# Loads of q and k with two tokens to a partition, a second pair of score banks, and a new order for the first tiles

## The chip, the cores and the metric

The kernel runs on one core of one Trainium2 chip. The metric is the device time of one execution in microseconds (us). Before the change the median of three runs is 902.49 us (900.86 to 902.79).

## The reference, cut to what matters

Three stages, all fp32. `attention` works on chunks of 32 tokens; each chunk sees 16 tokens to its left, 8 to its right and 8 memory tokens, so 64 keys. Its output goes through a SoLU layer with a normalisation, and that through a gated layer.

```python
# q, k, v: (4, 8, 768, 64); mem_k, mem_v: (4, 8, 8, 64)
for c in range(nc):                                    # 24 chunks of 32 tokens
    k_full = concat([mem_k, k[:, :, c*32-16 : c*32+40]])
    scores = matmul(q_c, k_full.T) / sqrt(64)
    a = exp(scores - max(scores)); a = a / (sum(a) + 1e-9)
    out[:, :, c*32:(c+1)*32] = matmul(a, v_full)
x = out.transpose(0, 2, 1, 3).reshape(3072, 512)
h = x @ w_in                                           # 512 -> 1024
ln = layernorm(h * softmax(h)) * g_ln
x = ln @ w_out                                         # 1024 -> 512
h = x @ moe2_w_in                                      # 512 -> 2048
out = (h * clip(h + 3, 0, 6) / 6) @ moe2_w_out         # 2048 -> 512
```

## The kernel before, in words

Tokens of a batch are worked in 8 tiles of 96 (TQ), three chunks each; a tile's keys are a window of 128 rows (NK): 120 tokens and 8 memory rows at rows 56 to 63. There are 32 tiles n in 4 batches. After attention the tokens go in blocks of 128 through the first layer (`hidden`, L1114 in the first batch and L1099 later), and the whole second layer follows from about 320 us on in products of 2x2 Strassen type (L1147, then L1408).

The change touches only the first batch (tiles 0 to 7) and the four tiles of the last batch that are transposed and copied in the first batch already ("ahead" tiles e = 0 to 3). The steps of one tile are these. SyncE issues the loads (`load_q` L475, `load_rows` L422, `load_memory` L426): one token lies on one partition, with its 8 heads of 64 numbers, 256 bytes each; a tile of keys takes four loads, since the window is cut and rearranged, and two more for the memory and the rows before the start. ScalarE issues those of tile 0's first half of keys. TensorE transposes q (`turn_q`, four transposes of 96x128) and k (`turn_k`, four of 128x128) through an identity (L991). ScalarE copies them out of PSUM (`copy_q` L1442, `copy_k` L1447). TensorE makes the scores (`scores`, L1044, 24 small matmuls in 48 records) into banks 0 and 1. VectorE takes the row maxima (`max_half`, L1786), ScalarE the exponentials (`exp_half`, four heads to a half, L1497), VectorE the sums and their reciprocals (`den_half` L1796, `rec_half` L1801) and scales (`scale_half`, L1806). TensorE transposes the probabilities (`turn_half`, L1052), ScalarE copies them (`copy_half`, L1472), TensorE multiplies with v (`attend`, L1073), ScalarE rounds (`high_x`, L1507) and VectorE makes the remainder (`low_x`, L1771). `hidden_part(m, x)` then makes a quarter of a block's first layer (six matmuls); it needs both `low_x` of its tiles and `low_weights(p)` on VectorE (L1771), whose upper part GpSimd casts (L718) as the weights arrive.

Every engine has its own program for the first batch, a list of such steps written out by hand (`first_batch` of each engine, L1177 for TensorE, and those of ScalarE, VectorE and SyncE). TensorE's has fillers, `keep_busy(times)` (L1175): `times` fp32 matmuls of 128x128x128 on the identity, into bank 7. The order of a list is kept; semaphores alone release steps. Since all scores go to the same two banks, `scores(n)` waits until both halves of `exp` of tile n-1 are done (`sexp_done`).

The ahead tiles are turned in bank 7 (`turn_ahead_q`, `turn_ahead_k`, also L991, into `q_ahead` and `k_ahead`).

Of the kernel before, what the change touches and what calls it, by code (L numbers as in the profile page):

```python
# [18 lines left out]
def attention_solu_hardswish(  # L19
# [59 lines left out]
    AHEAD = 4  # L79
    PIECES = 4  # L80
# [8 lines left out]
    with ExitStack() as ctx:  # L89
# [28 lines left out]
        q_raw = at("q_raw", 184, [TQ, 2, H, D], F32)  # L118
        k_raw = at("k_raw", 188, [P, 2, H, D], F32)
# [50 lines left out]
        score_ps = banks[0:TQ, 0:2, :].rearrange("p b (h n) -> p (b h) n", n=NK)  # L170
        turn_ps = [banks[:, 2, :], banks[:, 3, :]]
# [52 lines left out]
        score_cleared = sem("score_cleared")  # L224
# [135 lines left out]
        IDENT_READY, THREE_READY, HALF_READY = 2, 3, 4  # L360


# [6 lines left out]
        def raw_count(e):  # L369
            return 16 * (PIECES * (e // 2 + 1) + e // 2 + 2)  # L370

# [5 lines left out]
        def k_loads(n):  # L377
            if is_ahead(n):
                return 1
            return PIECES if is_joined(n) else window_loads(n // TILES, n % TILES)  # L380

# [45 lines left out]

        def load_before_start(queue, dst, src, here):
            queue.dma_start(dst[0:LEFT, 0], src[0, :, 0:LEFT, :].rearrange("h s d -> s h d")).then_inc(here[0], 16)
# [29 lines left out]
        def _(sp):  # L459
# [6 lines left out]
            def load_q(b, t):  # L466
# [5 lines left out]
                if is_ahead(n):  # L472
                    sp.dma_start(q_back[t % 2][:, :, :], q_dram[n - NA + AHEAD]).then_inc(q_in_here[t % 2], 16)
                    return
                sp.dma_start(q_in[:, t % 2], q[b, :, TQ * t:TQ * (t + 1), :].rearrange("h s d -> s h d")  # L475
                             ).then_inc(q_in_here[t % 2], 16)

            def load_k(b, t):
# [5 lines left out]
                if is_ahead(n):  # L484
                    sp.dma_start(k_back[t % 2][:, :, :], k_dram[n - NA + AHEAD]).then_inc(k_in_here[t % 2], 16)
                    return
                if is_joined(n):
# [4 lines left out]
            def load_ahead_q(e):  # L492
                t = ahead_tile(e)
                sp.wait_ge(w_lo_done, 2)
                if e >= 2:
                    sp.wait_ge(ahead_turned, 2 * e - 3)
                sp.dma_start(q_raw[:, e % 2], q[B - 1, :, TQ * t:TQ * (t + 1), :].rearrange("h s d -> s h d")
                             ).then_inc(raw_here[e % 2], 16)

            def load_ahead_k(e):  # L500
# [3 lines left out]
                load_rows(sp, k_raw, k, raw_here, B - 1, ahead_tile(e))  # L504
                if e < 2:
                    load_memory(sp, k_raw, mem_k, raw_here, B - 1, e)
# [6 lines left out]
            def first_batch():  # L513
                load_q(0, 0)
                load_rows(sp, k_in, k, k_in_here, 0, 0, (2, 3))
# [471 lines left out]
        def _(pe):  # L987
# [7 lines left out]

            def turn_q(t, ps):
                pe.wait_ge(q_in_here[t % 2], 16 * (t // 2 + 1))
                turn(ps, q_in[:, t % 2], TQ)

            def turn_k(t, ps):  # L1000
                pe.wait_ge(k_in_here[t % 2], kv_here(0, t))
                turn(ps, k_in[:, t % 2], NK)

            def turn_ahead_q(e):
                pe.wait_ge(raw_here[e % 2], raw_count(e))
                turn(ahead_ps, q_raw[:, e % 2], TQ, ahead_turned)

            def turn_ahead_k(e):
                turn(ahead_ps, k_raw[:, e % 2], NK, ahead_turned)
# [17 lines left out]
            def scores(n, very_first):  # L1027
# [7 lines left out]
                if very_first:  # L1035
                    pe.wait_ge(score_cleared, 2)
                else:
                    pe.wait_ge(sexp_done, 2 * n)
                for x in range(HB):
                    for c in range(TQ // CHUNK):  # L1040
                        rows = slice(CHUNK * c, CHUNK * (c + 1))
                        for e in range(2):
                            r = slice(D * e, D * e + D)
                            mm = pe.matmul(chunk_cols(score_ps[rows, HB * e + x, :], c), q_of[r, x, rows],  # L1044
# [126 lines left out]
            def keep_busy(times):  # L1171


                for _ in range(times):
                    pe.matmul(banks[:, 7, 0:P], ident[:, :], ident[:, :], start=True, stop=True)  # L1175

            def first_batch():  # L1177
                pe.wait_ge(fixed_ready, IDENT_READY)
                keep_busy(8)
# [4 lines left out]
                scores(0, True)  # L1184
# [12 lines left out]
                scores(2, False)  # L1197
# [3 lines left out]
                keep_busy(4)  # L1201
# [3 lines left out]
                keep_busy(2)  # L1205
                pe.wait_ge(prob_copied, 2)
                turn_half(1, 1)
                keep_busy(2)
# [21 lines left out]
                scores(4, False)  # L1230
# [15 lines left out]
                scores(5, False)  # L1246
# [25 lines left out]
                scores(6, False)  # L1272
# [21 lines left out]
                scores(7, False)  # L1294
# [11 lines left out]
            def batch(b, last=False, start=0):  # L1306
                for kk in range(start, TILES):
# [16 lines left out]
                    if w["own"]:  # L1324
                        scores(n, False)
# [113 lines left out]
        def _(act):  # L1439
            def copy_q(n, ps):  # L1440
                act.wait_ge(qk_turned, 2 * n + 1)
                nc.scalar.mul(q_t[:, :, :], ps[0][:, 0:KD * TQ], SCALE).then_inc(qk_copied, 1)  # L1442

            def copy_k(n, ps):
                act.wait_ge(qk_turned, 2 * n + 2)
                if not is_joined(n):
# [11 lines left out]
            def copy_ahead_q(e):  # L1458
                act.wait_ge(ahead_turned, 2 * e + 1)
                nc.scalar.mul(q_ahead[:, e], ahead_ps[:, 0:KD * TQ], SCALE).then_inc(ahead_copied, 1)  # L1460

            def copy_ahead_k(e):
                act.wait_ge(ahead_turned, 2 * e + 2)
                nc.scalar.copy(k_ahead[e][:, :, :], ahead_ps[:, 0:KD * NK]).then_inc(ahead_copied, 1)
# [25 lines left out]
            def exp_half(n, half):  # L1490
# [5 lines left out]
                for h in range(HB * half, HB * (half + 1)):  # L1496
                    last = nc.scalar.activation(prob[n % 2][:, h, :], score_ps[:, h, :], ACT.Exp, bias=smax[:, h:h + 1],  # L1497
# [70 lines left out]
            def first_batch():  # L1568
                load_rows(act, k_in, k, k_in_here, 0, 0, (0, 1))
                load_memory(act, k_in, mem_k, k_in_here, 0, 0)  # L1570
                load_before_start(act, k_in, k, k_in_here)
# [639 lines left out]
```

## Time and profile before

| | us |
|---|---|
| median of 3 runs | 902.49 (900.86 to 902.79) |
| the profiled execution's own time | 903.32 |
| its span | 901.5 |
| TensorE busy in the span | 876.4 |
| VectorE, ScalarE, GpSimd busy | 646.7, 460.5, 263.8 |

The profile is a record of one execution. Its times are counted from the span's start. Each engine's busy time is the union of its instructions; what stands behind an instruction's idle time is the engine or transfer that released it. TensorE has two rows, PE for matmuls (whose ends are modelled, and run over into the next) and PEld for weight loads. The granted clock is a share of TensorE's full speed. An fp32 matmul that is not a transpose leaves two records.

### The profile page before, as it was taken

To read this page: it belongs to the slowest core of one execution; us is meant where nothing else is said; L and a number is where in the kernel's file an instruction comes from. 1 tells how busy PE (TensorE), PEld (TensorE's weight loads), DVE (VectorE), ACT (ScalarE), POOL (GpSimd) and SP (SyncE) were. 2 spreads that over 40 slices of the span, in tenths; PEclk is the share of its full clock that TensorE was granted. 3 is DMA by queue.
4 is the path that set the end of the run, shared out by engine and by line. 5 is a ranking of instruction groups with operands and counts; after the bars stand their busy time and mean duration, and the time that the engine had idled before them with its cause. 6 is when DMAs were issued, how large, how long until landed. Compare 5 with 4: busy or idle time off the path is not lost.

```text
span 901.5 us, 18748 instructions
## 1 busy us (share of the span) xinstructions
PE 876.4 (97%) x7170; PEld 792.1 (88%) x7170; DVE 646.7 (72%) x1054; ACT 460.5 (51%) x1129; POOL 263.8 (29%) x308
## 2 busy tenths in 40 slices
PE   6899999999999999999999999999999999999998
PEld 5778988898888989899888888888799999999998
DVE  4768768787666778857685545554898887979784
ACT  5667555656565554537674555545754333333331
POOL 2474355465241453550122333223510000000000
PEclk8999999999999999999999999999999999999999
DMA  9965265554644474477733333333996434354341
GB/s 194 192 147 159 73 181 162 178 173 135 176 131 133 121 231 149 155 262 286 268 114 138 129 118 129 136 140 109 352 371 237 151 102 157 96 162 140 118 141 47
DMA packets 143496, 148.56 MB, mean 165 GB/s; under 512 B 91194, under 2 KB 102970, under 8 KB 142394
## 3 DMA queue, kind: packets, MB, share of 16 engines
q1 hardware_dynamic: 130272, 102.12, 37.3%
q0 software_dynamic: 7920, 38.94, 12.5%
q10 hardware_dynamic: 5226, 6.44, 2.2%
q8 instruction: 52, 0.85, 0.4%
q14 instruction: 26, 0.21, 0.1%
HBM read 89.92 MB, written 57.54 MB: 164 GB/s over the span
## 4 chain that ended last, share of the span: by engine, by line
PE 83%; DMA 5%; DVE 5%; ACT 3%; POOL 2%; issue 1%; SPq 1%; ACTq 0%; POOLq 0%; DVEq 0%
PE banks L1408 25%; PE banks L1147 25%; PE banks L1099 20%; PE banks L1114 3%; PE banks L1073 3%; PE banks L1044 2%; PE banks L991 2%; PE banks L1052 2%; PE banks L1090 2%; ACT prob L1497 1%; DMA xs_raw<-x_scratch 1%; POOL x_mix L897 1%; DMA x_mix<-x_scratch 1%; DMA x_mix_scratch<-x_mix 1%; DVE prob L1806 1%
## 5 line engine op out<-in xcount | busy, mean ns | idle before, releaser
L1408 PE MATMUL banks<-vs,gs 128*128 128x256 f32 x2016 | 242.8, 283 | 0.9 <-DMA vs<-v_split_scratch 0.8
L1408 PEld LDWEIGHTS banks<-vs,gs 128*128 128x128 f32 x2016 | 242.2, 192 | 1.6 <-DVE gs L1771 1.1
L1147 PE MATMUL banks<-xs,ws 128*128 128x512 f32 x1008 | 230.6, 390 | 0.5 <-ACT part L1550 0.2
L1147 PEld LDWEIGHTS banks<-xs,ws 128*128 128x128 f32 x1008 | 188.2, 188 | 41.6 <-issue 1.9
L1728 ACT CAST gs<-gs_raw 128x1792 fp32r<-128x1792 f32 x48 | 81.4, 1697 | 124.0 <-DVE gs_raw L2104 124.0
L1099 PE MATMUL banks<-y_t,w_out 128*128 128x384 f32 x768 | 141.1, 338 | 0.0
L1099 PEld LDWEIGHTS banks<-y_t,w_out 128*128 128x128 f32 x768 | 133.1, 188 | 0.8
L1099 PE MATMUL banks<-w_in,x_t 128*128 128x512 f32 x480 | 114.8, 395 | 1.1 <-DVE solu L1853 1.1
L1099 PEld LDWEIGHTS banks<-w_in,x_t 128*128 128x128 f32 x480 | 88.7, 188 | 19.9 <-DVE solu L1853 1.3
L2104 DVE TENSOR_TENSOR gs_raw<-gs_raw 128x256 f32<-128x256 f32 x192 | 82.2, 429 | 31.8 <-DMA gs_raw<-g_scratch 26.7
L1771 DVE TENSOR_TENSOR gs<-gs_raw,gs 128x1792 fp32r<-128x1792 f32 (+2 forms) x50 | 97.5, 1953 | 0.0
L1566 ACT ACTIVATE relu<-part,small 128x512 f32<-128x512 f32 x72 | 52.2, 724 | 86.1 <-DVE part L1895 86.0
L1497 ACT ACTIVATE prob<-banks,small 96x128 f32<-96x128 f32 x256 | 89.6, 370 | 9.3 <-DVE small L1786 9.3
L1904 DVE SCALAR_TENSOR_TENSOR part<-relu,part 128x512 f32<-128x512 f32 x72 | 53.7, 745 | 44.4 <-ACT relu L1566 44.4
L1895 DVE TENSOR_TENSOR part<-part,banks 128x512 f32<-128x512 f32 x72 | 49.4, 686 | 43.4 <-PE banks L1147 43.1
L1806 DVE TENSOR_TENSOR prob<-prob,small 96x512 f32<-96x512 f32 x64 | 56.3, 879 | 1.9
L941 POOL TENSOR_TENSOR ws<-ws_raw,ws 128x256 fp32r<-128x256 f32 x42 | 34.6, 835 | 74.1 <-ACT ws L1529 74.1
L1472 ACT COPY prob_t<-banks 128x384 f32<-128x384 f32 x64 | 28.3, 482 | 53.3 <-PE banks L1052 49.4
L1497 ACT ACTIVATION_READ_ACCUMULATOR prob<-banks,small 96x1 f32 x256 | 53.6, 209 | 0.0
L1839 DVE TENSOR_REDUCE small<-banks 128x1 f32<-128x1024 f32 x24 | 29.3, 1221 | 26.2 <-PE banks L1099 18.0
L1550 ACT COPY part<-banks 128x512 f32<-128x512 f32 x72 | 41.7, 579 | 12.1 <-PE banks L1147 11.0
L1786 DVE TENSOR_REDUCE small<-banks 96x4 f32<-96x512 f32 x64 | 42.1, 681 | 7.6 <-PE banks L1044 6.4
(104 smaller groups left out, 1012.7 us busy)
## 6 DMA issues: line engine op xcount, KB each, us to landing
g_scratch<-part SPq DMA_DIRECT2D x96, 256.0 KB, 2.0
gs_raw<-g_scratch SPq DMA_DIRECT2D x45, 512.0 KB, 4.0
x_scratch<-x_out ACTq DMA_DIRECT2D x32, 192.0 KB, 3.8
out_dram<-o_stage SPq DMA_DIRECT2D x11, 512.0 KB, 5.7
q_in<-in_q_dram SPq DMA_DIRECT2D x28, 192.0 KB, 3.0
v_split_scratch<-v_split POOLq DMA_DIRECT2D x3, 1792.0 KB, 7.6
ws<-w_split_scratch SPq DMA_DIRECT2D x21, 256.0 KB, 6.2
vs<-v_split_scratch SPq DMA_DIRECT2D x3, 1792.0 KB, 10.2
```

Of the source, the lines that this page charges most:

```text
L1099: mm = pe.matmul(psum, stationary(a, kc), moving(m, kc), start=(x == 0), stop=(x == len(passes) - 1))
L1147: mm = pe.matmul(ps, ws[:, W_OF[i], a, kc, :], xs[g][X_OF[i]][:, m, kc, :], start=(fresh and x == 0), stop=(x == len(passes) - 1), skip_gr ...
L1408: mm = pe.matmul(m_ps[i][:, s, :], gs[x][:, a, G_OF[i], s * P:(s + 1) * P], vs[p][:, m, V_OF[i], :], start=(p == 0 and s == 0 and y == 0), ...
L1497: last = nc.scalar.activation(prob[n % 2][:, h, :], score_ps[:, h, :], ACT.Exp, bias=smax[:, h:h + 1], accum_out=ssum[:, h:h + 1])
L1566: nc.scalar.activation(relu[r][:, :], src, ACT.Relu, bias=three).then_inc(relu_done[kind], 1)
L1728: nc.scalar.copy(gs[n % NGS][:, HI, :, :], gs_raw[n % NGS][:, :, :]).then_inc(gs_hi_done, 1)
L1771: return nc.vector.tensor_tensor(dst, src, hi.bitcast(F32), ALU.subtract)
L1786: nc.vector.tensor_reduce(smax[:, hs], score_ps[:, hs, :], AX_X, ALU.max, negate=True).then_inc(smax_done, 1)
L1806: nc.vector.tensor_tensor(prob[n % 2][:, hs, :], prob[n % 2][:, hs, :], srec[:, hs].unsqueeze(2).broadcast_to([TQ, HB, NK]), ALU.mult).the ...
L1895: nc.vector.tensor_tensor(part[e][:, :], part[e][:, :], ps, ALU.add).then_inc(sum_done[kind], 1)
L1904: nc.vector.scalar_tensor_tensor(out=part[e][:, :], in0=relu[r][:, :], scalar=6.0, in1=acc_ps[g] if kind == 21 else part[e][:, :], op0=ALU ...
L2104: nc.vector.tensor_tensor(gs_raw[x][:, to, :], gs_raw[x][:, a, :], gs_raw[x][:, b, :], op).then_inc(gt_done, 1)
```

## The change

In tiles 0 to 5 of the first batch, and in the four ahead tiles, q and k are loaded with two neighbouring tokens on one partition, so that each piece of memory read is 512 bytes. A q tile then lies on 48 partitions, a k tile on 64; tiles of even number use partitions 0 to 63, of odd number 64 to 127. A k tile takes two loads (and one for the memory in tiles 0, 1 and two ahead tiles) instead of four. Transposition is by `turn_pairs`: 16 matmuls of 64 columns of weights (one head, one token of the pair) by a moving identity of 48 columns, or for k by a permutation `order` of 64 columns, in place of four transposes. The copies on ScalarE put the tokens back in order by their access pattern. VectorE builds `order` at the start with eight small copies of the identity. Tiles 6 and 7 are loaded as before, into the same memory, behind a wait for tile 5's turns, and both get the memory rows of their own (one more load each).

The scores of tile 1 go to banks 6 and 7, which VectorE also clears at the start; `scores(1)` no longer waits for the exponentials of tile 0, and `scores(2)` waits for those of tile 0 instead of tile 1. The fillers are put in banks 5, 3 and 7. The four lists of the first batch are reordered in tiles 0 to 3.

```diff
+        second_score_ps = banks[0:TQ, 6:8, :].rearrange("p b (h n) -> p (b h) n", n=NK)
+        def load_pairs(queue, dst, src, here, s, at_pair):
+            pairs = slice(at_pair, at_pair + src.shape[1] // 2)
+            queue.dma_start(half_of(dst, s, pairs).rearrange("p h j d -> p h (j d)"),
+                            src.rearrange("h (p j) d -> p h (j d)", j=2)).then_inc(here[s], 16)
...
             def load_q / load_k:
+                if n < PAIRED: (PAIRED = 6)
+                    load_pairs(sp, q_two, ...) / load_key_pairs(sp, k_two, ...)
+                if n == PAIRED:
+                    sp.wait_ge(qk_turned, 2 * n - 1)      # load_k: 2 * n
...
+            def turn_pairs(ps, src, s, moving, turned=qk_turned):
+                width = moving.shape[1]
+                for h in range(H):
+                    rows = slice(D * (h % 2), D * (h % 2 + 1))
+                    for j in range(2):
+                        x = 2 * (h // 2) + j
+                        last = pe.matmul(ps[rows, x * width:(x + 1) * width],
+                                         half_of(src, s, slice(0, width))[:, h, j, :], moving,
+                                         start=True, stop=True, skip_group_check=True)
+                last.then_inc(turned, 1)
...
-                if very_first:
-                    pe.wait_ge(score_cleared, 2)
+                if n < 2:
+                    pe.wait_ge(fixed_by_dve, SCORES_CLEARED + 2 * n)
                 else:
-                    pe.wait_ge(sexp_done, 2 * n)
+                    pe.wait_ge(sexp_done, 2 if n == 2 else 2 * n)
...
             TensorE, first_batch:
                 turn_k(1, early_ps[1])
-                keep_busy(4)
-                scores(1, False)
+                keep_busy(4, 3)
                 pe.wait_ge(qk_copied, 3)
                 turn_q(2, early_ps[0])
-                keep_busy(2)
+                scores(1)
                 pe.wait_ge(qk_copied, 4)
                 turn_k(2, early_ps[1])
+                keep_busy(6, 3)
                 turn_half(0, 0)
...
                 turn_k(3, early_ps[1])
-                keep_busy(4)
+                pe.wait_ge(sexp_done, 4)
+                keep_busy(4, 7)
...
-                keep_busy(3)
-                scores(3, False)
-                pe.wait_ge(prob_copied, 3)
-                turn_half(2, 0)
+                keep_busy(3, 7)
                 pe.wait_ge(qk_copied, 7)
                 hidden_part(0, 0)
                 hidden_part(0, 1)
+                pe.wait_ge(prob_copied, 3)
+                turn_half(2, 0)
                 pe.wait_ge(qk_copied, 8)
+                scores(3)
                 hidden_part(0, 2)
...
             ScalarE, first_batch:
                 exp_half(0, 1)
+                act.wait_ge(scores_done, 4)
                 copy_q(2, early_ps)
                 copy_k(2, early_ps)
                 exp_half(1, 0)
+                copy_half(0, 0)
                 exp_half(1, 1)
-                copy_half(0, 0)
                 copy_half(0, 1)
...
                 copy_half(1, 0)
+                high_x(0, 0, 0)
                 copy_k(3, early_ps)
-                high_x(0, 0, 0)
+                copy_half(1, 1)
                 exp_half(2, 0)
-                copy_half(1, 1)
+                high_x(1, 1, 0)
                 exp_half(2, 1)
-                high_x(1, 1, 0)
                 copy_half(2, 0)
+                copy_half(2, 1)
                 exp_half(3, 0)
-                copy_half(2, 1)
                 exp_half(3, 1)
...
             VectorE, first_batch, after scale_half(1, 1) and max_half(2, 1):
                 low_x(0, 0, 0)
+                low_weights(1)
+                low_x(1, 1, 0)
+                low_weights(2)
                 den_half(2, 0)
                 rec_half(2, 0)
-                low_weights(2)
                 scale_half(2, 0)
-                low_x(1, 1, 0)
                 low_weights(3)
                 den_half(2, 1)
-                max_half(3, 0)
                 rec_half(2, 1)
                 scale_half(2, 1)
+                max_half(3, 0)
                 max_half(3, 1)
```

## Rows read from the trace of the kernel before

**Rows 1.** The page: TensorE, all engines' busy time and share of the span.
```profile
PE 876.4 (97%) x7170; PEld 792.1 (88%) x7170; DVE 646.7 (72%) x1054; ACT 460.5 (51%) x1129; POOL 263.8 (29%) x308
```
**Rows 2.** Stretches: length, busy time and instructions of each engine, granted clock, DMA share, GB/s.
```profile
10.00:11.00 1.00, 0.00 (x0) 0.00 (x0) 0.27 (x1) 1.00 (x8) 0.90 (x1) 1.00 1.26 164
...
14.00:15.00 1.00, 1.00 (x7) 1.00 (x6) 1.00 (x3) 0.40 (x1) 0.00 (x0) 0.50 1.04 208
...
54.00:55.00 1.00, 1.00 (x9) 0.86 (x5) 1.00 (x3) 0.75 (x5) 0.06 (x1) 0.50 0.73 169
...
80.00:120.00 40.00, 39.30 (x406) 35.66 (x404) 32.32 (x64) 25.06 (x100) 16.75 (x19) 1.00 0.41 101
```
**Rows 3.** The chain of waits up to 120 us: start, us, what.
```profile
2.08 4.31 DMA k_in<-in_k_dram
...
9.72 2.78 ACT prob L1497 x16
...
16.74 2.89 ACT prob L1497 x16
...
42.11 5.72 PE banks L1114 x24
...
71.02 0.33 PE banks L991 x4
...
72.77 0.44 PE banks L991 x4
...
84.96 0.67 PE banks L1044 x46
85.63 0.88 PE banks L1073 x16
```
**Rows 4.** Instructions in order of time, 5 to 31 us; idle time and releaser in brackets.
```profile
5.11 0.81 PE L991 MATMUL banks<-ident,q_in 96*128 96x96 f32 x4
...
7.13 0.59 ACT L1447 COPY k_t<-banks 128x512 f32<-128x512 f32 x1 [0.68 <-PE banks L991]
...
8.60 0.11 DVE L1782 MEMSET banks<- 32x64 f32 x1 [6.66 <-PE banks L1044]
...
8.93 1.06 PE L1175 MATMUL banks<-ident 128*128 128x128 f32 x8
...
13.83 0.69 DVE L1786 TENSOR_REDUCE small<-banks 96x4 f32<-96x512 f32 x1 [2.31 <-PE banks L1044]
...
25.45 1.04 POOL L718 CAST w_in<-w_later 128x1024 fp32r<-128x1024 f32 x1 [1.64 <-DMA w_later<-in_moe_w_in_dram]
...
30.19 1.22 DVE L1771 TENSOR_TENSOR w_in<-w_later,w_in 128x1024 fp32r<-128x1024 f32 x1
...
30.70 4.37 PE L1114 MATMUL banks<-w_in,x_t 128*128 128x512 f32 x18
```
**Rows 5.** The same view, 36 to 51 us.
```profile
36.85 1.22 DVE L1839 TENSOR_REDUCE small<-banks 128x1 f32<-128x1024 f32 x1 [2.64 <-PE banks L1114]
...
38.11 1.11 ACT L1512 ACTIVATE h_exp<-banks,small 128x1024 f32<-128x1024 f32 x1 [0.42 <-DVE small L1839]
...
50.98 1.61 SPq L422 DMA_DIRECT2D k_in<-in_k_dram  x4
```
**Rows 6.** Waits of TensorE from 45 to 165 us: total, times, longest.
```profile
PE banks L1052 <- DVE prob L1806: 3.0, 2, 1.8
PE banks L991 <- DVE y_t L1771: 1.0, 1, 1.0
PE banks L1114 <- DVE x_t L1771: 0.8, 1, 0.8
```
**Rows 7.** DMA queues, 0 to 60 us: packets, MB, share of 16 engines.
```profile
q1 hardware_dynamic: 26336, 6.47, 59.7%
q0 software_dynamic: 1184, 4.20, 25.2%
```

More of the change, by code:

```diff
@@ L117, in attention_solu_hardswish @@
         w_later = at("w_later", 112, [P, 6, PIECE], F32)
[L118 to L119 removed]
+        q_two = at("q_two", 136, [P, H, 2, D], F32)
+        k_two = at("k_two", 140, [P, H, 2, D], F32)
+        order = at("order", 162.5, [P, NK // 2], F32)
+        q_raw = at("q_raw", 184, [P, H, 2, D], F32)
+        k_raw = at("k_raw", 188, [P, H, 2, D], F32)
         q_ahead = at("q_ahead", 192, [P, AHEAD, KD, TQ], F32)
@@ L426, in load_memory, with half_of, load_key_pairs, load_memory_pairs @@
             queue.dma_start(dst[MEM, t % 2], mem[b].rearrange("h s d -> s h d")).then_inc(here[t % 2], 16)
+        def half_of(ap, s, pairs):
+            return ap[P // 2 * s + pairs.start:P // 2 * s + pairs.stop]
+        def load_pairs(queue, dst, src, here, s, at_pair):
+            pairs = slice(at_pair, at_pair + src.shape[1] // 2)
+            queue.dma_start(half_of(dst, s, pairs).rearrange("p h j d -> p h (j d)"),
+                            src.rearrange("h (p j) d -> p h (j d)", j=2)).then_inc(here[s], 16)
+        def load_key_pairs(queue, dst, here, b, t, pieces=(0, 1)):
+            first = TQ * t - LEFT
+            for x in pieces:
+                lo, hi = (max(0, -first), 56) if x == 0 else (56, min(WIN, S - first))
+                load_pairs(queue, dst, k[b, :, first + lo:first + hi, :], here, t % 2, (lo if x == 0 else 64) // 2)
+        def load_memory_pairs(queue, dst, here, b, s):
+            load_pairs(queue, dst, mem_k[b], here, s, MEM.start // 2)
         def load_before_start(queue, dst, src, here):
@@ L1025, in turn_qk, with scores @@
                     turn(turn_ps[1], k_in[:, s], NK)
-            def scores(n, very_first):
+            def scores(n):
                 if is_ahead(n):
@@ L1043, in scores @@
                             r = slice(D * e, D * e + D)
-                            mm = pe.matmul(chunk_cols(score_ps[rows, HB * e + x, :], c), q_of[r, x, rows],
+                            mm = pe.matmul(chunk_cols(scores_of(n)[rows, HB * e + x, :], c), q_of[r, x, rows],
                                            chunk_cols(k_of[r, x, :], c), start=True, stop=True, skip_group_check=True)
@@ L1169, in begin_next, with keep_busy @@
                 product(i, 0, ps, fresh_bank)
-            def keep_busy(times):
+            def keep_busy(times, bank):
                 for _ in range(times):
-                    pe.matmul(banks[:, 7, 0:P], ident[:, :], ident[:, :], start=True, stop=True)
+                    pe.matmul(banks[:, bank, 0:P], ident[:, :], ident[:, :], start=True, stop=True)
             def first_batch():
                 pe.wait_ge(fixed_ready, IDENT_READY)
-                keep_busy(8)
+                keep_busy(8, 5)
                 turn_q(0, early_ps[0])
@@ L1196, in first_batch @@
                 turn_q(3, early_ps[0])
-                scores(2, False)
+                scores(2)
                 turn_half(0, 1)
@@ L1229, in first_batch @@
                 turn_half(3, 0)
-                scores(4, False)
+                scores(4)
                 pe.wait_ge(prob_copied, 7)
@@ L1245, in first_batch @@
                 attend(0, 3, False)
-                scores(5, False)
+                scores(5)
                 pe.wait_ge(qk_copied, 12)
@@ L1271, in first_batch @@
                 turn_half(5, 1)
-                scores(6, False)
+                scores(6)
                 attend(0, 5, False)
@@ L1293, in first_batch @@
                 turn_half(6, 1)
-                scores(7, False)
+                scores(7)
                 pe.wait_ge(ahead_copied, 7)
@@ L1324, in batch @@
                     if w["own"]:
-                        scores(n, False)
+                        scores(n)
                     if w["own"] and w["before"]:
@@ L1445, in copy_k @@
                 act.wait_ge(qk_turned, 2 * n + 2)
+                if n < PAIRED:
+                    nc.scalar.copy(split_pairs(k_t[0][:, :, :]), turned_pairs(ps[1], NK)).then_inc(qk_copied, 1)
+                    return
                 if not is_joined(n):
@@ L1773, in clear_scores @@
             def clear_scores():
-                for half in range(2):
-                    nc.vector.memset(score_ps[:, HB * half:HB * (half + 1), :], MASKED).then_inc(score_cleared, 1)
+                for ps in (score_ps, second_score_ps):
+                    for half in range(2):
+                        nc.vector.memset(ps[:, HB * half:HB * (half + 1), :], MASKED).then_inc(fixed_by_dve, 1)
             def max_half(n, half):
@@ L2055, in batch, with order_keys @@
                         gate(0, 0, 21)
+            def order_keys():
+                dve.wait_ge(fixed_ready, IDENT_READY)
+                for s in range(2):
+                    left = P // 2 * s
+                    for to, of, cols in ((0, 0, 32), (32, 36, 12), (44, 32, 4), (48, 48, 16)):
+                        rows = slice(left, left + P // 2)
+                        last = nc.vector.tensor_copy(order[rows, to:to + cols], ident[rows, left + of:left + of + cols])
+                last.then_inc(fixed_by_dve, 1)
+            order_keys()
             clear_scores()
```

91 lines of the change are left out of this document (65 added, 26 removed).

## The prediction

> **What bounds the kernel now.** I began with the page: TensorE is busy 876.4 of 901.5 us [rows 1], so there are 25 us in all to be had from its gaps. Then busy time by stretch: from 80 us on it is full (39.30 of 40 us in the first of these stretches), while in the first microseconds there are whole ones in which it does nothing, and others at half clock, 0.50 granted, which is the lower of its two levels, 1.2 GHz [rows 2]. The change works inside 0 to 80 us only. Hence the question is by how much the work at 80 us starts earlier or later; all that follows is moved by that.
>
> The chain of waits over that stretch says what sets the pace [rows 3]. It begins with the keys of tile 0, which land at 6.39 us (2.08 + 4.31). Then the exponentials of tile 0 hold everything, 2.78 us, since scores(1) needs their banks; then those of tile 1, 2.89 us, for scores(2). Up to 30 us ScalarE and the hand-over of the score banks are the bound, not TensorE. From the hidden layer of block 1 at 42.11 us on, TensorE is the bound, with three short gaps in which it waits for VectorE: about 1.8, 0.8 and 1.0 us [rows 6]. A microsecond won before 42 us is therefore worth something only if it gets past 42 us, and a microsecond of TensorE work added after it is paid, but for what those gaps take up.
>
> **The change, part by part.**
>
> *Second pair of score banks, new order.* I follow each list with durations from rows: an exp half 1.39 us (2.78 / 2), a copy of k 0.59, of q or a probability half 0.5, a maximum 0.69 and a scaling about as much, a lower weight part 1.22, two filler records 0.265 (1.06 / 4), scores 0.67, attend 0.88, a hidden part 1.4 (5.72 / 4) [rows 3, 4]. Before, exp of tile 1 starts at 16.74. After, scores(1) runs at about 11.4 and ScalarE goes from exp of tile 0 (10.25 to 13.05) over two copies to exp of tile 1 at 14.15, with one copy put between its halves, done at 17.45 instead of 19.6. Then turn_half(1,0) ends at 19.4, attend(0,0) at 20.3, exp half (2,0) runs from 22.5 to 23.9, high_x of tile 1 until 24.4, and low_x of tile 1 until 25.0, so the first hidden part starts at 25.0 instead of 30.7 [rows 4]. That is 5.7 us. But the second hidden part needs all four lower weight parts, and VectorE has two of them, with a sum, a reciprocal and a scaling between, behind low_x of tile 1: 25.0 + 1.2 + 1.0 + 1.2 = 28.4. (The cast of the last piece begins at 25.45 already in the kernel before and takes 1.04 [rows 4], so the weights are no later than that.) TensorE stands from 26.4 to 28.4, then does part 1, turn_half(2,0), scores(3), part 2, turn_half(2,1) and part 3, and ends near 34.1, where before it was 36.85 [rows 5]: 2.7 us are left. ScalarE now has both copies of tile 2's probabilities ahead of exp of tile 3, and the second comes at 32.6: exp of tile 3 runs from 33.1 to 35.9, and the exponentials of block 0 at 36.4 instead of 38.11 [rows 5]. 1.7 us are left.
>
> *turn_pairs.* Transposing a tile now takes 16 matmuls for q and 16 for k instead of 4 and 4, and they leave two records each. No row shows one of 64 rows by 64 columns. Four transposes of 128 moving columns take 0.44 us [rows 3], 0.86 ns a column, two clocks of 2.4 GHz; an fp32 matmul leaves two records, so I put it at four clocks, 1.67 ns a column (the fillers, 0.265 for 128, are no faster). Attend has 8 matmuls with 96 moving columns in two column halves and takes 0.88 us [rows 3]; 8 x 96 x 1.67 ns, halved by the two column halves, make 0.64, so 0.24 is fixed. Scores, 24 matmuls of 64 columns over six places in the array, are 0.43 by that rate and 0.67 measured: 0.24 again. By this reckoning k costs 16 x 64 x 1.67 / 2 + 0.24 = 1.09 us against 0.44, and q 16 x 48 x 1.67 / 2 + 0.24 = 0.88 against 0.33 [rows 3]: 0.65 and 0.55 more. Lower end: 16 of the 24 matmuls of scores, 0.45 each, so 0.0 for k and 0.1 for q. Upper end: the column halves don't overlap, since two heads' matmuls alternate only in pairs: 1.95 and 1.52, so 1.5 and 1.2 more. I take 0.65 and 0.55, as attend is the nearest row by shape.
>
> In tiles 0 to 3 the extra lies mostly in TensorE's idle time, and I have it in the times above: exp of tile 0 begins at 10.25 instead of 9.6, 0.6 us late, since turn_k(1) is late. From 34 us it counts. Between the end of block 0's hidden layer and the start of block 1's stand three turns of q and two of k (tiles 4, 5 and ahead 0): 3 x 0.55 + 2 x 0.65 = 2.95 us. Step by step, with turn_q(5) released by a copy at 39.3, it comes to a start of 41.55 against 42.11 [rows 3]. Of the 5.7 us that had been won there are 0.55 left.
>
> The rest: turn_k(5), 0.65, falls into the gap of 1.8 us in front of turn_half(4,1) [rows 6], free. turn_ahead_q(1) 0.55, k(1) 0.65, q(2) 0.55 stand where TensorE is full: 1.75. turn_ahead_k(2) and q(3), 1.2, have the gap of 0.8 us in front of block 3: 0.4 stays. turn_ahead_k(3), 0.65, comes before the gap of 1.0 us, but holds up the turn of the normalised block whose copies end that gap: 0.3. Sum: -0.55 + 1.75 + 0.4 + 0.3 = +1.9 us.
>
> *Clock.* After the gap of 1.8 us at 50 us the clock falls to 0.50 for about three microseconds [rows 2, 6], all full of work, which costs some 1.7 us. With turn_k(5) in it, that gap is 1.1 us. Whether it then still falls I can't say; I take half, -0.7. So +1.2.
>
> *Loads.* On the hardware queue a packet of 246 bytes takes 0.597 x 60 x 16 / 26336 = 21.8 ns, and on the other queue 3.5 KB take 204 ns [rows 7], 0.089 and 0.057 ns a byte. A 512-byte packet is thus between 29 and 44 ns. About 16,600 of the 26,336 packets are q and k of the ten tiles, half as many after: between 0 and 7.6 us of the 60 in which the DMA engines are busy. But only one wait of TensorE for a transfer stands in the chain, the keys of tile 0 [rows 3]. The first turn begins at 5.11 behind the fillers [rows 4], and with some 1.1 us for the dearer turn_q(0) the keys are wanted at 6.0. So landing earlier gives at most 0.4, which the dearer turns take: ScalarE has k at 7.75, before 7.72. The Trainium skill, "DMA: Bandwidth & Descriptors", section Specifications, asks for at least 512 B for line rate, below which the engine does a read-modify-write. If that were all of the difference, tile 0's keys could land before 5.1, and the time would be the same, because the fillers and turn_q stand first. Weights come sooner, too; they are not what is late. SyncE's new waits for turn 5 stand before load_q(6) and load_k(6). The latter is issued at 50.98 [rows 5], and turn_k(5) is over by 48.2: nothing. The one more load each for tiles 6 and 7 and the fewer pieces elsewhere are nothing either.
>
> *Building the order, clearing four banks.* Eight copies at 0.11 [rows 4] and two more clears end by 4.5 us, scores(0) is at 7.9: nothing. ScalarE's reordered copies have as many elements: nothing; at worst (a slower pattern, half as long again) 0.3 us each on some.
>
> The sum goes against the profiled execution, 901.5 of span in 903.32 us, 0.8 above the median. From the median: 902.49 + 1.2 = 903.7 us.
>
> The Trainium skill, "TensorEngine Tiling (Array Packing)", section Key Properties, has a rule against this change: changing the tiling mode drains TensorE. Here the fixed 0.24 us found above agrees with such a drain, and it is in my sum. If it weren't, each of the twelve later turns would be 0.24 cheaper, and the time near 901.
>
> **Rivals.** *A, the forecast:* 902.7 to 904.4 as the clock decides, 902 to 905.5 with small errors in ten steps.
>
> *B, the turns are cheap.* Scores do put six places of the array to use [rows 3]; if the pairs flow as densely, a tile costs 0.1 more. Then block 1 starts about 1.5 us earlier, as ScalarE allows, the later extras make +0.3, and the clock gives between 0 and 1.7: 899.6 to 901.3, say 900.5. Against it: only two places are used here.
>
> *C, the halves don't overlap.* At 1.5 and 1.2 us more per turn, block 1's start is 3.1 us late, and 1.2 + 1.5 + 1.2 + (2.7 - 0.8) + 1.2 = 7 us come behind: about 912. Against it: attend is faster than that. Each 0.1 us on every turn costs about 1.0 us in all, so from some 1.16 us for a turn of k on the kernel is slower by over 0.2%.
>
> *D, the stall for the lower weight parts.* TensorE stands 2.0 us at 26.4, in the middle of block 0. A stand of this length came before the half-clock stretch at 54 us [rows 2, 6]. If the clock falls, the hidden parts and turns behind lose 1.5 us, exp of tile 3 and block 1 follow: 905.2. Against it: VectorE may get to the weights sooner.
>
> *E, the won time survives.* The turns cost as forecast, but the gaps of rows 6 take up more than I allow, or ScalarE's order lets block 1 start sooner: -1 to -2.5, 900.8.
>
> **Chances.** This kernel's runs can tell 0.2%, 1.8 us, from no change, so "same" is 900.7 to 904.3. A 0.42 (0.02 faster, 0.28 same, 0.12 slower), B 0.30 (0.27, 0.03, 0), C 0.08 slower, D 0.12 (0.04 same, 0.08 slower), E 0.08 (0.05, 0.03, 0). Faster 0.34, same 0.38, slower 0.28. The range must hold B's middle and D: 899.5 to 907.5. It leaves out C and B's end.
>
> **What would show it.** Right: scores(1) before exp of tile 0 ends; exp of tile 1 from about 14; the first hidden part near 25 and a stand of 2 us behind it; block 1 near 41.5; turns of 0.9 and 1.1 us in the full stretch. A turn of k under 0.7 us is B, over 1.4 is C. Full clock at 54 us decides the 1.7. Wrong altogether: if block 1 starts where I say and the work at 80 us doesn't follow from it by the turns' extras, or if anything past 80 us changes but in its start.

## The result

The changed kernel takes 918.23 us (median of 4 runs, 913.08 to 921.41) against 901.67 (4 runs); the ratio is 1.0184, 95% interval 1.012 to 1.0247. It is slower by 16.6 us. Forecast were 903.7 us and a range of 899.5 to 907.5: wrong.

### The profile after

The page first: TensorE's busy time and share of the span, against [rows 1].

```profile
span 919.6 us, 19880 instructions
...
PE 901.6 (98%) x7738; PEld 813.9 (89%) x7738; DVE 645.7 (70%) x1064; ACT 460.1 (50%) x1129; POOL 261.1 (28%) x308
```

TensorE is busy 25 us longer, with 568 more records. The chain of waits, against [rows 3] (start, us, what):

```profile
5.31 5.02 PE banks L1047 x93
10.33 1.02 PE banks L1114 x48
...
13.30 2.00 PE banks L1245 x8
...
57.83 7.74 PE banks L1184 x24
...
69.13 1.10 PE banks L1047 x32
...
81.79 0.67 PE banks L1114 x46
...
99.34 4.20 PE banks L1169 x24
```

L1047 is turn_pairs, L1114 the scores, L1245 the fillers, L1184 the first batch's hidden layer, L1169 the product with w_out. That product is a good mark, since from there on TensorE is full: it begins at 99.3 in the chain, in the kernel before at 80.1. So 19.2 us of delay are there by then; the span is 18.1 us longer, so about one comes back later (the kernel before has one more stretch at the lower clock, 121.8 to 125.2 us, and the changed one has none there). Up to 34 us the chain is TensorE's alone, where before it was the exponentials. And what is in it takes longer than later on: scores 1.02 us against 0.67 at 81.79 us, eight filler records 2.00 us against 1.06 in [rows 4]. In order of time (start, us, what, idle time and releaser):

```profile
5.24 1.98 PE L1047 MATMUL banks<-ident,q_two 48*64 48x48 f32 x32
...
18.16 2.02 PE L1047 MATMUL banks<-order,k_two 64*64 64x64 f32 x32
...
33.45 1.22 PE L1245 MATMUL banks<-ident 128*128 128x128 f32 x4
...
35.01 0.64 PE L1245 MATMUL banks<-ident 128*128 128x128 f32 x4
...
38.13 1.63 PE L1184 MATMUL banks<-w_in,x_t 128*128 128x512 f32 x6 [0.60 <-issue]
...
50.17 1.14 PE L1047 MATMUL banks<-ident,q_raw 48*64 48x48 f32 x32
...
53.59 0.52 PE L1114 MATMUL banks<-k_t,q_t 64*32 64x64 f32 x26 [1.44 <-issue]
```

The same four filler records take 1.22 us at 33.5 and 0.64 at 35.0. So TensorE was at half rate, the lower of its two levels (1.2 GHz), from the start until about 34 us, while the granted clock is shown as 1.00. As I read it, the column notes a grant that changes, and not that the engine had not come up yet. A second stretch of half rate is noted, 55 to 62 us (stretch, busy times, then granted clock, DMA share, GB/s):

```profile
20.00:21.00 1.00, 1.00 (x8) 0.89 (x5) 0.97 (x3) 0.78 (x3) 1.00 (x2) 1.00 1.27 200
...
57.00:58.00 1.00, 1.00 (x17) 0.88 (x14) 0.00 (x0) 0.14 (x1) 0.00 (x0) 0.50 0.30 66
```

### The profile page after: what moved, and what is told of

Read it like the earlier page. It is cut to its first block, busy times and chain, and to the rows that moved or that the text cites. A ratio compares the mean times of both kernels' runs of the same rounds, so it can differ in the third digit from the quotient of the medians.

```text
span 919.6 us, 19880 instructions
## 1 busy us (share of the span) xinstructions
PE 901.6 (98%) x7738; PEld 813.9 (89%) x7738; DVE 645.7 (70%) x1064; ACT 460.1 (50%) x1129; POOL 261.1 (28%) x308
## 4 chain that ended last, share of the span: by engine, by line
PE 85%; DMA 5%; DVE 4%; ACT 2%; POOL 2%; issue 1%; SPq 1%; ACTq 0%; POOLq 0%; DVEq 0%
PE banks L1479 26%; PE banks L1217 22%; PE banks L1169 19%; PE banks L1047 3%; PE banks L1143 3%; PE banks L1184 3%; PE banks L1114 2%; PE banks L1122 2%; DMA xs_raw<-x_scratch 2%; PE banks L1160 2%; PE banks L1036 1%; PE banks L1245 1%; DMA x_mix<-x_scratch 1%; POOL x_mix L942 1%; DVE prob L1891 1%
## 5 line engine op out<-in xcount | busy, mean ns | idle before, releaser
L1169 PE MATMUL banks<-y_t,w_out 128*128 128x384 f32 x768 | 140.9, 338 | 0.0
L1169 PEld LDWEIGHTS banks<-y_t,w_out 128*128 128x128 f32 x768 | 132.9, 188 | 0.9
L1169 PE MATMUL banks<-w_in,x_t 128*128 128x512 f32 x480 | 114.8, 395 | 1.0 <-DVE solu L1938 1.0
L1169 PEld LDWEIGHTS banks<-w_in,x_t 128*128 128x128 f32 x480 | 88.6, 188 | 19.9 <-DVE solu L1938 1.1
L1555 ACT COPY prob_t<-banks 128x384 f32<-128x384 f32 x64 | 28.4, 482 | 64.6 <-PE banks L1122 57.8
L1924 DVE TENSOR_REDUCE small<-banks 128x1 f32<-128x1024 f32 x24 | 29.3, 1222 | 30.8 <-PE banks L1169 19.5
L1871 DVE TENSOR_REDUCE small<-banks 96x4 f32<-96x512 f32 x64 | 42.1, 682 | 12.3 <-PE banks L1114 11.0
```

Source lines behind the costliest of these rows:

```text
L1169: mm = pe.matmul(psum, stationary(a, kc), moving(m, kc), start=(x == 0), stop=(x == len(passes) - 1))
L1871: nc.vector.tensor_reduce(smax[:, hs], scores_of(n)[:, hs, :], AX_X, ALU.max, negate=True).then_inc(smax_done, 1)
```

## The experiments

Theory 1: the thin matmuls of turn_pairs keep TensorE from coming up to its full rate, and make half rate last longer once it is there. Rival 2: the new order does it. Rival 3: the turns are dear whatever the clock does. Three marks are read from one profile of each kernel: the starts of the first hidden part, of block 1 and of the product with w_out. The stretches of half rate are those up to 100 us in which the granted clock reads 0.50. Every kernel also starts at half rate, with 1.00 shown, which durations alone tell; it is over between 4.5 and 7.5 us, and where it lasts longer the row says "start".

| kernel | half rate, us | first hidden | block 1 | w_out | ratio to before, 95% interval |
|---|---|---|---|---|---|
| before | 12.6-16, 19.4-22.8, 53.5-57 | 30.7 | 42.1 | 79.9 | 1 |
| changed | start-34, 55.4-62.2 | 38.1 | 57.8 | 99.1 | 1.0184 (1.012-1.0247) |
| e1_order_only | 18.8-22.2, 32.5-35.9 | 28.0 | 44.9 | 81.2 | 0.9991 (0.9963-1.0019) |
| e2_pairs_only | 14.7-31.8, 35.2-38.6 | 39.4 | 53.2 | 93.4 | 1.0166 (1.0113-1.0219) |
| e3_fill16 | 21.8-28.6 | 33.5 | 50.5 | 90.6 | 1.0138 (1.0085-1.0191) |
| e4_thin_turns | 13.3-20.1, 23.5-26.9 | 34.7 | 47.2 | 86.1 | 1.0074 (1.0049-1.01) |
| e5_again | none | 28.4 | 39.8 | 76.0 | 0.9966 (0.9948-0.9985) |
| e6_pairs_filled | start-17 | 36.9 | 50.8 | 91.7 | 1.0136 (1.0092-1.0181) |
| e7_ahead_pairs | 14-24.3, 44.8-51.6 | 30.8 | 46.7 | 88.7 | 1.0087 (1.0056-1.0117) |
| e8_order_filled | 54.3-57.7 | 27.7 | 43.5 | 81.2 | 1.0005 (0.9987-1.0023) |
| e9_filled_ahead | none | 28.1 | 40.0 | 80.2 | 1.0006 (0.9989-1.0022) |
| e10_only50 | 12.7-16.1, 19.5-22.9 | 30.7 | 42.1 | 78.3 | 1.0003 (0.9986-1.002) |
| e13_after_filled | 14.9-28.5 | 33.6 | 50.6 | 90.7 | 1.0139 (1.0104-1.0174) |

**e1_order_only.**

```diff
-                    turn_pairs(ps, q_two, t % 2, q_order(t % 2))      # and all paired loads and copies
+                turn(ps, q_in[:, t % 2], TQ)
```

> The changed kernel with the loads, transposes and copies of before: only the second pair of score banks and the new order are left of the change. Theory 1 (clock): the changed kernel lost its time because TensorE never came up to its full rate in the first 34 us; fillers take 0.25 us a record there and 0.13 later. What kept it down are the many thin matmuls of turn_pairs. Then this kernel is at full rate from about 6 us as before, and the order gives what I had reckoned without dearer turns: 898 to 901 us. Rival 2 (order): the new order, with its fillers in other places, is what keeps TensorE slow; then this kernel is slow as well, 912 us or more, with its first hidden part at 38 us or later. Rival 3 (turns cost PE time only, no clock): this kernel is at 901, and the turn in the thin form costs the 16 us whatever the clock does.

901.28 us against 902.27. Rival 2 falls: full rate by 5 us. The order by itself gains nothing that can be measured. Its first hidden part comes 2.7 us early, block 1 is 2.8 us late, and TensorE waits for loads that the kernel before had in time:

```profile
10.91 0.52 PE L1017 MATMUL banks<-ident,q_in 96*128 96x96 f32 x4 [1.23 <-DMA q_in<-in_q_dram]
...
18.56 0.83 PE L1017 MATMUL banks<-ident,k_in 128*128 128x128 f32 x4 [2.03 <-DMA k_in<-in_k_dram]
...
31.39 2.01 PE L1159 MATMUL banks<-w_in,x_t 128*128 128x512 f32 x6 [1.77 <-DVE w_in L1824]
```

The last row is the stand for the lower weight parts, with half rate a microsecond behind it (rival D of the forecast).

**e2_pairs_only.**

The changed kernel with the lists of all three engines in the order of before, and one pair of score banks:

```diff
-        return second_score_ps if n == 1 else score_ps
+        return score_ps
```

> The changed kernel with the lists of before and one pair of score banks: only the paired loads and turn_pairs are left of the change. Theory 1 (clock): half rate until 30 us or later, and the time is 915 to 925 us. Rival 2 (order): about 902 + 4 for the dearer turns, 904 to 908. Under rival 3 between 912 and 920 with fillers at 0.13 us a record from 9 us on.

915.99 us. The pairs alone bring most of the loss, 13.7 of 16.6 us. In this profile TensorE came up at the start (its first turn takes 1.17 us), fell to half rate behind the stand of 2.46 us, and stayed at half rate for 17 us, where the kernel before was back after 3:

```profile
4.91 1.17 PE L1047 MATMUL banks<-ident,q_two 48*64 48x48 f32 x32
...
14.38 1.11 PE L1114 MATMUL banks<-k_t,q_t 64*32 64x64 f32 x48 [2.46 <-ACT prob L1579]
15.42 1.98 PE L1047 MATMUL banks<-ident,q_two 48*64 48x48 f32 x32
```

**e3_fill16.**

```diff
-                keep_busy(8, 5)
+                keep_busy(16, 5)
```

> The changed kernel with 16 fillers instead of 8 ahead of the first turn. They end 1.7 us (at full rate) to 3.4 us later. Theory 1 (clock): if what counts is dense work of the full array before the thin turns start, TensorE comes up to full rate within the fillers and the turns run at 0.9 and 1.1 us instead of 2.0: 903 to 910 us. If the thin turns themselves bring the rate down again, half rate comes back by 15 us and little is won: 915 to 922. Rival 3: 2 to 3 us slower than the changed kernel, 920 to 924.

913.54 us: TensorE comes up within the fillers (32 records in 5.34 us, where 16 take 3.78 in the changed kernel), and the turns behind run at 1.2 us; neither half of the expectation holds in full. Full rate goes on through all turns until a stand within a run, turn_q(3), with TensorE idle for 2.90 us between its third matmul record and its fourth and no semaphore between them:

```profile
6.80 1.17 PE L1047 MATMUL banks<-ident,q_two 48*64 48x48 f32 x32
...
17.49 0.37 PE L1047 MATMUL banks<-ident,q_two 48*64 48x48 f32 x3
20.75 1.13 PE L1047 MATMUL banks<-ident,q_two 48*64 48x48 f32 x29 [2.90 <-issue]
```

**e4_thin_turns.**

```diff
+            def turn_thin(ps, src, width, turned=qk_turned):
+                for h in range(H):
+                    rows, c = slice(D * (h % 2), D * (h % 2 + 1)), h // 2
+                    last = pe.matmul(ps[rows, c * width:(c + 1) * width], src[:, h, :], ident[0:width, 0:width],
+                                     start=True, stop=True, skip_group_check=True)
```

> The kernel before, with its loads, its order and its one pair of score banks; only the transposes of q and k of tiles 0 to 5 and the ahead tiles are made by 8 fp32 matmuls of 64 weight columns instead of 4 transposes of 128. Theory 1 (clock), if the form of the turns alone does it: half rate for long at the start and 910 to 920 us. If the loads or the partitions of the pairs matter, full rate from 6 us and 902 + 3 for the dearer turns: 903 to 907.

908.83 us: the form of the turn, with the loads of before, already costs 6.6 us and brings longer stretches of half rate (10.2 us in all up to 30 us, against 6.8 in the kernel before). It lies between the two expectations.

**e5_before_filled and e5_again.**

```diff
-                keep_busy(4)
+                keep_busy(15)
                 scores(1, False)
...
+                keep_busy(12)
                 scores(2, False)
...
+                pe.wait_ge(ahead_copied, 2)
+                keep_busy(7)
                 pe.wait_ge(qk_copied, 12)
                 turn_half(4, 1)
```

> The kernel before with 11 more fillers in its first stand (ahead of scores(1)), 12 in its second (ahead of scores(2)) and 7 in the one at 50 us. Theory 1 (clock: a stand of TensorE of 1.8 to 2.9 us brings half rate a little later, dense work of the full array keeps it away): no granted 0.50 before 60 us, and where the half-rate stretches lay on the path (13 to 16, 20 to 22.6, 54 to 56.5 us) time comes back: 898 to 900.5 us. Rival (the stands don't matter, the rate falls by what comes after them): 0.50 stays, 902 to 905, since some fillers hold up the path.

898.96 us, 0.9962 (0.9936 to 0.9989), and once the start is over no half rate before 118 us.

> The kernel before with 30 more fillers in its three stands once more, in five rounds, since its gain (0.9962, interval 0.9936 to 0.9989) is near what can be told. If it is real: ratio 0.9945 to 0.998. If it was chance: 0.999 to 1.001.

899.29 us against 902.63. The gain of 3 us is real, and this kernel beats both. The fillers stand where TensorE waited anyway; the last seven wait for a copy of ScalarE first.

**e6_pairs_filled.** Edit: e2 with the fillers of e5.

> The paired loads and turn_pairs under the lists of before, with the same added fillers. Without them: 915.99 us, half rate from 14.2 to 31.6 and 35.4 to 38.7 us. Theory 1: with the stand filled the rate stays full, although the turns are thin; turns take 0.9 to 1.1 us each instead of 2.0 and what is left is their price on TensorE, 904 to 908 us. Rival (thin turns bring the rate down by themselves): half rate by 20 us all the same and 912 to 917.

913.53 us, still within the rival's range, but not for its reason. TensorE again did not come up at the start; it came up within the 30 filler records at 13 us, and from then on the rate is full, turns and all, so thin turns didn't bring it down by themselves where no stand came:

```profile
5.24 1.98 PE L1047 MATMUL banks<-ident,q_two 48*64 48x48 f32 x32
...
13.23 5.28 PE L1245 MATMUL banks<-ident 128*128 128x128 f32 x30
18.44 0.74 PE L1114 MATMUL banks<-k_t,q_t 64*32 64x64 f32 x48
19.10 1.17 PE L1047 MATMUL banks<-ident,q_two 48*64 48x48 f32 x32
```

What is left is not the price of the turns alone. scores(1) starts 5.6 us later than in e5_again (18.44 against 12.79), and part of that are the fillers themselves: the exponentials of tile 0, for which scores(1) waits, end at 16.7 us, and at half rate the fillers last until 18.4. From there to the first hidden part it takes 2.9 us more than e5_again, which is four turns at full price, since the fillers leave no idle time to hide them in. From the first hidden part to w_out it is 54.7 us against 47.6, 7.1 us more for the twelve later turns, all at full rate; the forecast had 2.95 + 2.45 = 5.4 for them.

**e7_ahead_pairs.**

```diff
-                turn(ahead_ps, q_raw[:, e % 2], TQ, ahead_turned)
+                turn_pairs(ahead_ps, q_raw, e % 2, q_order(e % 2), ahead_turned)
```

> The kernel before with paired loads and turn_pairs in the four ahead tiles alone. The term of the sum for dearer turns by itself: eight turns with 4.8 us more of TensorE time (0.55 and 0.65 each), of which some 1 to 2 us fall into its gaps: 905 to 907 us with the half-rate stretches as before. If thin turns lengthen the half-rate stretch at 54 us, 907 to 910. If a turn costs nothing more than its columns (rival B of the forecast), 902 to 903.

909.48 us, at the upper end of the second range. Again TensorE stands within a run, and half rate comes right behind it, in the turn of k and block 1:

```profile
41.16 0.25 PE L1088 MATMUL banks<-ident,prob 96*128 96x96 f32 x1
44.44 0.41 PE L1088 MATMUL banks<-ident,prob 96*128 96x96 f32 x3 [3.03 <-issue]
44.77 2.03 PE L1019 MATMUL banks<-order,k_raw 64*64 64x64 f32 x32
46.73 8.00 PE L1150 MATMUL banks<-w_in,x_t 128*128 128x512 f32 x24
```

This profile also holds a warning for theory 1. Up to 38 us TensorE's program is that of the kernel before, with no thin turn in it, and yet there is one stretch of half rate of 10.2 us (14.0 to 24.3), where the kernel before had two of 3.4:

```profile
18.62 1.10 PE L1080 MATMUL banks<-k_t,q_t 64*32 64x64 f32 x48 [2.25 <-ACT prob L1539]
...
21.19 1.91 PE L1211 MATMUL banks<-ident 128*128 128x128 f32 x8
```

So a long stretch does not need thin turns. Here it cost nothing, since the first hidden part begins at 30.8 as before.

**e8_order_filled.**

```diff
+                keep_busy(9, 5)
                 turn_k(3, early_ps[1])
...
+                keep_busy(7, 7)
                 attend(0, 1, False)
...
                 hidden_part(0, 0)
+                keep_busy(8, 7)
                 hidden_part(0, 1)
```

> The second pair of score banks and the new order with the loads and turns of before, and fillers in the stands of TensorE that this kernel had: 9 ahead of turn_k(3), 7 ahead of attend(0,1), 8 between the first two hidden parts. Without them: 901.28 us, half rate at 18.9 to 22.9 and 32.3 to 35.6 us. Theory 1: no 0.50 before 50 us, block 1 starts 2 to 3 us earlier, 897.5 to 899.5 us. Rival: the order's gain is eaten by late loads and the weights, not by the clock: 901 to 902.

902.18 us: a miss for theory 1, the rival holds. With full rate until 54 us block 1 begins at 43.5, against 39.8 in e5, where the old order is held at full rate. So the new order is worse than the old one by 3.7 us there. (This is a comparison of single profiles, the slowest run of this kernel, 905.73 us, and one of the fastest of e5; the medians are 2.9 us apart.) The second hidden part waits until 31.36 for lower weights (and 28.4 was forecast), because VectorE gets to them late:

```profile
23.61 0.56 DVE L1827 TENSOR_TENSOR x_t<-banks,x_t 128x384 fp32r<-128x384 f32 x1 [4.39 <-ACT x_t L1562]
...
27.05 0.56 DVE L1827 TENSOR_TENSOR x_t<-banks,x_t 128x384 fp32r<-128x384 f32 x1 [1.75 <-ACT x_t L1562]
27.52 1.55 DVE L1827 TENSOR_TENSOR w_in<-w_later,w_in 128x1024 fp32r<-128x1024 f32 x1
...
30.09 1.21 DVE L1827 TENSOR_TENSOR w_in<-w_later,w_in 128x1024 fp32r<-128x1024 f32 x1
```

VectorE stands 4.4 us with low_weights(1) queued behind low_x of tile 0, where the old list has it ahead; GpSimd had cast its upper part by 19.5 us.

**e9_filled_ahead.** Edit: e7 with the fillers of e5.

> Paired loads and turn_pairs in the four ahead tiles alone, with the added fillers of e5: the price of eight turns at full rate. e6_pairs_filled had turns of 1.10 us for q and 1.13 for k, so 0.77 and 0.69 more each, 5.8 us; 0.8 and part of another 1 us fall into gaps: 4 to 5 us above e5_again, 903 to 904, if there is no stand within a run of matmuls. e7_ahead_pairs had such a stand of 3.03 us, within turn_half(3,1), with no semaphore there, behind 935 records. If it comes from the transfer of the next block of TensorE's instructions, it stands behind as many records here, which is some 90 records earlier in the program (in scores(4)), or it is gone if that transfer is in time; if it comes from the work itself it is in turn_half(3,1) again.

902.2 us, 2.9 above e5_again by the medians and 4.2 at w_out in the profiles; no stand within a run and no half rate. That is the price of eight turns when the clock is held. The stand of e7 is gone with 92 more records (matmuls and weight loads) ahead of its place; so the turns alone don't bring it.

**e10_only50.** Edit: e5 with the last of its three additions alone.

> The kernel before with 7 fillers in the stand at 50 us alone. The half-rate stretch at 54 to 56.5 us lies where TensorE is full; without it 1.7 us come back, and the start with its two half-rate stretches is as before: 899.5 to 900.5 against 901.5. If the first two stretches were on the path, too, e5_again is faster by another 1 to 2 us; if not, both are the same.

901.7 us against 902.63, ratio 1.0003: no difference by the runs. In the profile w_out begins 1.6 us earlier. So the other two additions should carry most of e5's gain (its first hidden part begins 2.3 us earlier); no run has them alone.

**e13_after_filled.** Edit: the changed kernel with keep_busy(13, 5) at the start and keep_busy(8, 7) between the first two hidden parts.

> The changed kernel with 13 fillers instead of 8 at the start and 8 more between the first two hidden parts. Theory (clock, price of turns and a late instruction block together): full rate from about 5 us; if no stand within a run of matmuls comes, there is no half rate before 50 us and the time is 907 to 910 us, which is then the price of the turns; with such a stand, half rate behind it and 911 to 914 as in e3_fill16.

913.33 us. Full rate from about 5 us, no long stand up to there, and half rate at 14.9 us all the same, behind a wait of only 1.10 us for q:

```profile
13.03 1.14 PE L1047 MATMUL banks<-ident,q_two 48*64 48x48 f32 x32 [1.10 <-DMA q_two<-in_q_dram]
14.11 0.74 PE L1114 MATMUL banks<-k_t,q_t 64*32 64x64 f32 x48
14.77 1.97 PE L1047 MATMUL banks<-order,k_two 64*64 64x64 f32 x32
```

In the kernel before, a stand of 1.80 us at 26 to 28 us, among fillers and transposes, did nothing. So the expectation, half rate only behind a stand within a run, is wrong. That the thin turns made a shorter wait enough is how I read it, but no run takes that wait out alone, and the stand of 1.8 us goes both ways: in e2 half rate came with its end, at 35.2 us, in e6 it did not. I have no run of the changed kernel at full rate throughout, so its price without the clock is not measured.

## Why the prediction was wrong

*The step that failed* is the one on which all times before 42 us rest: "I follow each list with durations from rows". The rows were of a TensorE at full rate from about 6 us on, but for two short stretches. That the rate itself hangs on what the turns are made of, I had allowed for at 50 us alone, and rival D for one stand. The first hidden part came at 38.1 instead of 25.0, block 1 at 57.8 instead of 41.55. So 16 us of the error had arisen by then. With it fell "in tiles 0 to 3 the extra lies mostly in TensorE's idle time": up to 35 us the chain of the changed kernel is TensorE's without a stand, so there was no idle time for the extra to lie in. The row that could have warned me is in [rows 4]: the first transposes take 0.81 us, and the same four less than two microseconds later 0.49. So the engine comes up only between the two, right where the change puts thin matmuls.

```profile
6.93 0.49 PE L991 MATMUL banks<-ident,q_in 96*128 96x96 f32 x4
```

*How the 19.2 us at w_out divide.* Block 1 is 15.7 us late in the changed kernel. With 16 fillers at the start (e3) it is 8.4 late. Of the 7.3 us between the two, 4.6 are there at the first hidden part already (38.1 against 33.5): that is the start at half rate, and the medians say 4.7. (The runs of the changed kernel lie between 913 and 921, perhaps since the start doesn't go alike in all.) The other 2.7 arise behind it, with the stand of 1.44 us within the scores at 52 us and the half rate from 55.4 us on, neither of which e3 has. The order by itself is 1.4 late at full rate (e8). The remaining 7 are the pairs in tiles 0 to 5: their price, e3's stand of 2.90 us within a run and its half rate from 21.8 to 28.6 us together; these I could not part. Behind block 1 the changed kernel takes 41.3 us to w_out against 37.8, the last 3.5. With the old order and the rate held, the twelve later turns cost 7.1 us (e6). So clock and price both carry the loss; how much is whose in the changed kernel stays open.

*Price of a turn.* Forecast 1.09 us for k and 0.88 for q. In e6 and e9, at full rate, 32 records of k take 1.13 us from start to the next start and 32 of q 1.10. k was right; q was too cheap, since 48 columns take as long as 64, 34 ns a record. I had let the cost fall with the columns, with a fixed part for each tile instead of each record. The Trainium skill, "TensorEngine Tiling (Array Packing)", section Instruction Overhead, says that one column costs as much as 60; these rows agree so far as they go, 48 columns costing nearly what 64 do. Rivals B and C are out. From block 1 to w_out six such turns cost 3.9 us (40.2 in e9, 36.2 in e5), where 2.45 were forecast: q's 0.2 three times is 0.6 of the difference, and the rest would be the gaps, in which I had let 1.15 us of the extra disappear.

*The early gain.* 5.7 us for the first hidden part was too much even with the old turns: e8, at full rate, has 3.0. Loads of q, k and v come too late for a list that runs ahead (e1), and low_weights(1) is queued behind low_x(0). I had both at hand in the lists, and I took "weights are no later than that" from GpSimd's cast, not from what VectorE can get to.

*Clock at 50 us.* The 1.7 us are right in the profile (e10: 1.6) but don't show in the medians. The sum took 0.7 as half of them, which is 0.85. And the changed kernel did not gain there: half rate came from 55.4 to 62.2 us, 6.8 us where it had been 3.4. The gap of 1.8 us is gone from it (TensorE waits for nothing there), but the stand of 1.44 us comes ahead of it.

*Loads.* A packet of the hardware queue in the first 60 us now has 375 bytes on average and takes 36 ns (0.494 x 60 x 16 / 13140), 0.096 ns a byte; before it was 0.089 [rows 7]. There is no gain a byte in it. The first keys are no bound, as forecast.

```profile
q1 hardware_dynamic: 13140, 4.93, 49.4%
```

*What was right:* scores(1) no longer waits for exponentials, the stand behind the first hidden part (1.6 to 1.8 us in the changed kernel, e1 and e3), no wait of TensorE for a load between 57 and 98 us in spite of SyncE's new waits, and ScalarE's reordered copies at no cost (0.49 and 0.58 us, as before).

## What to carry to other kernels

A duration from the trace of before holds only at the rate that the engine had there. Where a change puts small matmuls in the place of full ones near the start or among stands of TensorE, price it also at half rate, and look in the new trace at fillers or any fixed shape, since the granted clock can read 1.00 while they take up to double. And a stand of TensorE that waits for another engine can be worth filling: 30 fillers in the kernel before gave 3 us (0.9966). It is no rule: 24 in the new order gave nothing (e8, 1.0005 against 0.9991), and fillers that last longer than the stand hold up what comes behind them (e6).

## What was not expected of the hardware

- At the start, TensorE did everything at half rate for 29 us behind 16 filler records and thin turns, with 1.00 in the granted clock; with transposes in their place it came up between about 5 us (e1, whose first four take 0.54 us) and 7.5 us (e9, where four at 7.0 us still take 0.78), and with 26 or 32 filler records within them. In e2, with the same 16 fillers and thin turns, it did come up: the start does not go alike each time, and one profile of each kernel is all there is.
- Half rate lasted 3.4 us each time in the kernel before and 17 us among thin turns (e2), though TensorE was busy in nearly all of it; but it also lasted 10.2 us with transposes and fillers (e7).
- In three kernels with more TensorE instructions it stood 1.4 to 3.0 us within a run of matmuls (changed, e3, e7), behind 1448, 695 and 935 records, matmuls and weight loads together, with the DMA engines busy. In e3 and e7 one transfer of the instruction queue falls into that stretch, in the changed kernel none does. e2, e6 and e9 had no such stand, e13 one of 0.65 us in block 1, with the DMA engines nearly idle. A late block of instructions is my reading; it is not shown, and the changed kernel and e13 speak against it as the only cause.
